# The first loads of an FFT convolution kernel are reordered and held, and its second transform gets a filler and a split first step

**Profiler page.** One profiled execution on the slowest core, in us unless ns is written; L12 is line 12 of the kernel. 1 busy time (PEld: TensorE's weight loads), 2 busy tenths in 40 slices (PEclk: granted clock), 3 DMA queues, 4 the chain that ended last, 5 costly groups with the idle time before them and its releaser, 6 DMA issues.

```text
span 1663.9 us, 27012 instructions
## 1 busy us (share of the span) xinstructions
PE 1644.2 (99%) x9545; PEld 1582.7 (95%) x9545; DVE 1340.6 (81%) x2109; ACT 1191.5 (72%) x2265; POOL 481.6 (29%) x261
## 2 busy tenths in 40 slices
PE   8999999999999999999999999999999999999999
PEld 7899888888799999999999999999999999999998
DVE  5756899999788888888887888878888788887886
ACT  2344667677577777777777777777777777777776
POOL 0000000000034333344333444434444334443333
PEclk9999999999999999999999999999999999999999
DMA  7979689996602111111111211111111211112100
GB/s 213 288 240 289 188 231 298 291 276 181 176 25 65 46 45 45 51 58 45 45 45 53 62 45 45 45 57 52 45 45 45 62 53 45 45 45 63 45 20 15
DMA packets 158926, 167.66 MB, mean 101 GB/s; under 512 B 10440, under 2 KB 136936, under 8 KB 158792
## 3 DMA queue, kind: packets, MB, share of 16 engines
q1 hardware_dynamic: 158272, 165.75, 33.8%
q10 hardware_dynamic: 520, 0.18, 0.0%
HBM read 115.10 MB, written 50.79 MB: 100 GB/s over the span
## 4 chain that ended last, share of the span: by engine, by line
PE 95%; DVE 2%; DMA 2%; ACT 1%; issue 1%; ACTq 0%; SPq 0%; DVEq 0%
PE f_ps L629 11%; PE f_ps L631 11%; PE o_ps L646 11%; PE o_ps L644 11%; PE o_ps L645 11%; PE f_ps L630 11%; PE a_ps L540 7%; PE b_ps L596 4%; PE x_ps L565 4%; PE x_ps L566 4%; PE x_ps L567 4%; PE y_ps L620 3%; PE y_ps L619 3%; PE a_ps L524 1%; PE r_ps L514 1%
## 5 line engine op out<-in xcount | busy, mean ns | idle before, releaser
L906 DVE SCALAR_TENSOR_TENSOR gf<-ng,oma,f_ps 128x390 f32<-128x390 f32 x1024 | 611.7, 619 | 161.3 <-ACT ng L753 153.6
L504 POOL TENSOR_TENSOR gl<-gf,gh 128x780 fp32r<-128x780 f32 x255 | 481.0, 1886 | 865.7 <-ACT gh L757 865.7
L753 ACT ACTIVATE ng<-f_ps 128x390 f32<-128x390 f32 x1024 | 501.6, 491 | 204.3 <-PE f_ps L631 190.0
L757 ACT ACTIVATE gh<-gf 128x780 fp32r<-128x780 f32 x512 | 438.7, 857 | 73.1 <-DVE gf L906 68.6
L629 PE MATMUL f_ps<-zh,wa 128*128 128x390 f32 x1024 | 354.1, 346 | 1.9 <-DVE zl L896 1.9
L644 PE MATMUL o_ps<-gh,wa 128*128 128x390 f32 x1024 | 349.0, 341 | 2.7 <-DVE gl L911 1.5
L646 PE MATMUL o_ps<-gh,wa 128*128 128x390 f32 x1024 | 347.8, 340 | 0.0
L631 PE MATMUL f_ps<-zh,wa 128*128 128x390 f32 x1024 | 347.7, 340 | 0.0
L645 PE MATMUL o_ps<-gl,wa 128*128 128x390 f32 x1024 | 346.5, 338 | 0.0
L630 PE MATMUL f_ps<-zl,wa 128*128 128x390 f32 x1024 | 346.1, 338 | 0.0
L911 DVE TENSOR_TENSOR gl<-gf,gh 128x780 fp32r<-128x780 f32 x257 | 250.0, 973 | 67.7 <-ACT gh L757 59.7
(11 more groups left out here) (61 smaller groups left out, 1840.8 us busy)
## 6 DMA issues: line engine op xcount, KB each, us to landing
xvb<-in_xv SPq DMA_DIRECT2D x64, 392.0 KB
fm<-dft SPq DMA_DIRECT2D x91, 256.0 KB, 3.5
bd<-Bs SPq DMA_DIRECT2D x90, 256.0 KB, 3.7
pq<-bd SPq DMA_DIRECT2D x122, 182.0 KB
spill<-sp_sb SPq DMA_DIRECT2D x72, 192.0 KB, 4.1
A<-spill SPq DMA_DIRECT2D x36, 384.0 KB, 5.0
xgb<-in_xg SPq DMA_DIRECT2D x64, 195.0 KB, 2.9
out<-ob SPq DMA_DIRECT2D x64, 195.0 KB, 2.0
```

The lines of the kernel that those rows point to most:

```text
L504: pool.tensor_tensor(gl[:, p % GP, :, 0:W], gf[p % FP][:, :, 0:W], gh[:, p % GP, :, 0:W].bitcast(F32), ALU.subtract).then_inc(gl_pool, 1)
L753: act.activation(ng[:, q % NR, 0:W], f_ps[:, q % FR, 0:W], ACT.Relu, scale=-1.0).then_inc(ng_ready, 1)
L757: act.activation(gh[:, p % GP, :, 0:W], gf[p % FP][:, :, 0:W], ACT.Copy).then_inc(gh_ready, 1)
L906: dve.scalar_tensor_tensor(gf[p % FP][:, q % 2, 0:W], ng[:, q % NR, 0:W], oma[:, j:j + 1], f_ps[:, q % FR, 0:W], ALU.mult, ALU.add).then_i ...
```

**Starting point.**

| what | value |
|---|---|
| time, median of 3 runs | 1667.13 us (1663.13 to 1667.97) |
| the profiled execution: its time, its span | 1665.7 us, 1663.9 us |
| TensorE matmuls busy | 1644.2 us (99%) |
| VectorE busy | 1340.6 us (81%) |
| ScalarE busy | 1191.5 us (72%) |
| chain that ended last, TensorE's share | 95% |

**Task.**

```python
batch, seq, d_model, filter_order = 2, 12480, 128, 64
d_ff = 2048
h_filt = (np.maximum(pos_emb @ w1, 0.0) @ w2) * np.exp(-0.01 * np.arange(S))[:, None]
u = x * v
Uf = np.fft.rfft(u, n=2 * S, axis=1)
Hf = np.fft.rfft(h_filt, n=2 * S, axis=0)
y = np.fft.irfft(Uf * Hf[None], n=2 * S, axis=1)[:, :S, :]
z = (x * y).reshape(B * S, D)
h = z @ w_in
g = np.maximum(h, 0.0) + alpha * np.minimum(h, 0.0)
return g @ w_out
```

**Modification.** On SyncE's queue, the second x, v load waits until the second `pos` tile has landed, and all later ones until the first x, v has landed. On ScalarE's queue the broadcast of the window is issued second instead of fourth. VectorE multiplies the first x and v before it waits for the window. Ahead of the second transform TensorE waits for the first table and runs five matmuls whose result nobody reads. The first step of that transform no longer waits for the low part at its beginning: its four matmuls on the high part are put first, the two on the low part last.

```diff
--- before.py
+++ after.py
@@ -346,7 +346,9 @@
             sp.dma_start(d1[:, :], dft1).then_inc(d1_loaded, 16)
             load_pos(1)
             load_x(0)
+            sp.wait_ge(pos_loaded[1], 16)
             load_x(1)
+            sp.wait_ge(xv_loaded[1], 16)
             load_pos(2)
             load_x(2)
             load_pos(3)
@@ -558,6 +560,10 @@
                 first_transform(i)
             pe.wait_ge(im_loaded, 16)
             pe.wait_ge(s_evac, NGR)
+            pe.wait_ge(fm_loaded[0], 16)
+            for _ in range(5):
+                pe.matmul(b_ps[:, 0, :, :].rearrange("q r n -> q (r n)")[:, 0:512], fm[:, 0, 0, 0, :], fm[:, 0, :, :, :].rearrange("q h r n -> q (h r n)"),
+                          start=True, stop=True)
 
             def product(ps, matrix, data, start, stop):
 
@@ -569,7 +575,8 @@
             def products(k):
                 p, f = k % 2, k % TABLES
                 pe.wait_ge(fm_loaded[f], (k // TABLES + 1) * 16)
-                pe.wait_ge(al_ready, k + 1)
+                if k:
+                    pe.wait_ge(al_ready, k + 1)
                 if k >= 2:
                     pe.wait_ge(p_done, 2 * (k - 1))
                 cos, sin = [[fm[:, f, h, r, :] for h in range(2)] for r in range(2)]
@@ -577,6 +584,17 @@
                 re, im_ = [[a[:, p, r, :] for a in (Ah, Al)] for r in range(2)]
                 x_re, x_im = x_ps[:, p, 0, 0:NSIG], x_ps[:, p, 1, 0:NSIG]
                 only_real = k in (0, K1 - 1)
+                if k == 0:
+                    pe.wait_ge(ah_ready, 1)
+                    pe.matmul(x_re, cos[0], re[0], start=True, stop=False)
+                    pe.matmul(x_re, cos[1], re[0], start=False, stop=False)
+                    pe.wait_ge(fneg_ready, 1)
+                    pe.matmul(x_im, neg[0], re[0], start=True, stop=False)
+                    pe.matmul(x_im, neg[1], re[0], start=False, stop=False)
+                    pe.wait_ge(al_ready, 1)
+                    pe.matmul(x_re, cos[0], re[1], start=False, stop=True)
+                    pe.matmul(x_im, neg[0], re[1], start=False, stop=True).then_inc(x_ready, 1)
+                    return
                 product(x_re, cos, re, True, only_real)
                 if not only_real:
                     product(x_re, sin, im_, False, True)
@@ -665,9 +683,9 @@
         @block.scalar
         def _(act):
             act.dma_start(w1d[:, :], w1).then_inc(w1_loaded, 16)
+            act.dma_start(winb[:, :], winj.partition_broadcast(ROWS)).then_inc(win_loaded, 16)
             act.dma_start(w2d[:, :], w2).then_inc(w2_loaded, 16)
             act.dma_start(wina[:, 0:1], wins).then_inc(win_loaded, 16)
-            act.dma_start(winb[:, :], winj.partition_broadcast(ROWS)).then_inc(win_loaded, 16)
             act.wait_ge(zeroed, 1)
             act.activation(table_sb[0:ROWS, 0:1], lead[0:ROWS, 0:1], ACT.Relu)
 
@@ -781,8 +799,6 @@
 
         @block.vector
         def _(dve):
-            dve.wait_ge(win_loaded, 16 * 2)
-
             def filter_window(m):
                 dve.wait_ge(h_ready, m + 1)
                 spot = slice(m * TOK, (m + 1) * TOK)
@@ -807,10 +823,10 @@
                 dve.tensor_copy(sp_sb[:, n % 3, :, g * G:(g + 1) * G],
                                 a_ps[:, psum_of(i), :, KEPT * 4:NP].rearrange("q j k -> q k j")).then_inc(s_evac, 1)
 
+            gate_in(0)
+            dve.wait_ge(win_loaded, 16 * 2)
             for m in range(TILES):
                 filter_window(m)
-                if m == 0:
-                    gate_in(0)
                 if m <= PAIRED:
                     gate_in(m + 1)
                 for i in groups_of(m):
```

**Predicted.** TensorE was taken as full outside two short stretches, so savings before 180 us should reach the end: 1667.1 - 4.5 - 1.5 = 1661.1 us. Predicted 1661.0 us, range 1657.0 to 1665.5.

**Outcome.** Change in run time: -0.22%.

| | before | after |
|---|---|---|
| median | 1665.14 us (17 runs) | 1661.19 us (17 runs, 1659.08 to 1665.49) |
| ratio, 95% interval | | 0.9978 (0.9972 to 0.9985) |
| profiled execution: time, span | 1665.7 us, 1663.9 us | 1662.8 us, 1661.0 us |

The change makes the kernel faster by 0.22%, which is 3.7 us (2.5 to 4.7 us by the interval). The forecast started from a median of three runs, 1667.13 us; that of 17 runs is 2.0 us lower. Of the forecast gain of 6.1 us, 3.7 came.

The account below looks back on a forecast made before the run.

Parts of the forecast that it names:

- the first stretch: Kernel start, up to the first transform and second filter tile: starting them sooner, at about 9 and 10 us, saves 4.5 us.
- The second stretch: Beginning of the second transform: filler and high part first close TensorE's 2.59 us gap and keep full clock, saving 1.5 us.
- The other side: Both stretches: early groups lack x and v, and the filler runs at half clock; costs 1 to 2 us, giving 1668.5 us.

**Why the prediction was right in direction and time, and too large in gain.**

**What was right.** The first x, v product stood behind the broadcast window and one filter tile in VectorE's program, and TensorE stood idle for it. With that order alone changed, the kernel took 1663.42 us against 1665.25 us (ratio 0.9985, 0.9977 to 0.9994). With all edits of the first stretch (order, broadcast window issued sooner, x and v loads held) the ratio was 0.9985 too (0.9974 to 0.9995). This is the main cause of the measured gain: VectorE multiplies the first x and v before it waits for the window, and the order alone brings about 2.5 of the 3.7 us (1.0 to 3.8 by the interval). The estimate that the transform would start at about 9 us and the second filter tile at about 10 was met: 9.25 and 10.60 us, against 11.87 and 14.59.

**What was too large: the gain of the first stretch, taken as 4.5 us.** All its edits together measured about 2.5 us. The prediction said that loads held back would eat some of the lead, and counted too little for what a full queue takes. At the matmuls of the fourth filter tile (tile 3) the lead over the kernel before was 5.8 us; then TensorE waited 2.63 us for tile 4 of `pos`, and 3.1 us were left. Holding the loads is not what caused the wait: with the two waits that hold the x and v loads taken out it was 2.63 us again, and the ratio 0.9971 (0.9960 to 0.9983). Nor is it only the order on the queue. With that tile loaded two loads sooner the wait moved on to tile 5, shortened to 1.19 us, and the ratio stayed at 0.9979. The DMA share between 12 and 20 us was 0.96 to 0.98 after the change, and 0.95 to 0.99 with the tile sooner. An engine that starts 5 us earlier on queues that are already this busy runs into them. That bandwidth is the limit there is argued from these rows; no run with less traffic was made.

**The second error: one trace's clock was taken for the kernel's.** In the trace that the prediction read, the granted clock was 0.50 for 6.8 us from 11.8 us on. The kernel with the edits of the second transform alone has the very same code up to 155 us; it showed 3.4 us of it, and was 2.07 us ahead when the first high part was split. Against that trace the whole change leads by 4.1 us at filter tile 3 (14.90 against 18.99) and by 1.4 us at tile 4 (20.75 against 22.15). The same holds at the second transform: 6.8 us at half clock in the trace that was read, 3.4 us in the two others with the old code there, and from the split of the first high part to VectorE's second sum 10.71 against 9.60 us. So part of what the trace seemed to offer was the draw of one execution.

At equal time at half clock the early edits are worth less than their ratios say. With 3.4 us of it each, the kernel with VectorE's order alone split the first high part at 161.67 us and the one with the old start at 162.32, 0.65 us apart. With 6.8 us each, the kernel with all edits of the start stood at 163.42 and the kernel before at 164.39, 0.97 us apart. The rest of the roughly 2.5 us would then have to come from a clock that falls less often or for less time when TensorE's idle gaps change. That is argued from one trace each, and not shown. The runs point the same way. The mean granted clock moved from 0.9963 (28 runs of the kernel before) to 0.9985 (17 runs after); the 28 are not the runs that the change was timed against, and 19 more of the kernel before, on another chip, gave 0.9955. As a loss, (one minus the clock) times the span, the 28 and the 17 runs have 6.2 and 2.5 us. Among runs of one kernel (the 28, and the 19), 1 us more of this loss goes with 0.59 and 0.44 us of time. By that slope the better clock goes with 1.6 to 2.2 of the 3.7 us; this is a correlation, not an experiment. The Trainium skill (TensorE: Matmul & The Clock Gate, Part 1) says that one kernel shows different numbers of slow matmuls at its start from run to run; the traces here show the like behind an idle gap, with 6.8 and 3.4 us for the same code.

The draw has a third place, which neither the prediction nor the pair of traces shows. The prediction took TensorE as full elsewhere, by its reading from 20 to 40 us. But between the second and the third stage, near 440 us, TensorE idles 2.2 to 2.5 us in every trace, in code that the change leaves alone. The clock stayed at 1.00 behind it in four traces (the kernel before and after among them), fell for 3.4 us in one and for 6.8 us in three. The first matmul behind the gap and the first one that reads `gh`, in the kernel before and with the edits of the second transform alone, one fence each:

```profile
446.12 0.43 PE L619 MATMUL y_ps<-d,bb 91*128 91x98 f32 x2 [2.20 <-issue]
...
454.54 0.45 PE L644 MATMUL o_ps<-gh,wa 128*128 128x390 f32 x1 [0.53 <-DVE gl L911]
```

```profile
442.54 0.72 PE L635 MATMUL y_ps<-d,bb 91*128 91x98 f32 x2 [2.49 <-issue]
...
453.07 0.45 PE L660 MATMUL o_ps<-gh,wa 128*128 128x390 f32 x1 [0.53 <-DVE gl L927]
```

From one to the other it is 8.42 us at full clock and 10.53 with 6.8 us at half clock. A draw of 2.1 us, as large as the gain of the second transform, so comes on top in each execution, and a lead read near 160 us says little about the end of that execution: this kernel was 3.6 us ahead at 442.54 and 1.5 us ahead by the spans.

**The second stretch, taken as 1.5 us, fits the traces.** From the split of the first high part to VectorE's second sum (`Y` of the second frequency), the kernels without its edits took 9.60 to 10.71 us and those with them 8.49 to 8.51 us, so 1.1 to 2.2 us are saved in the traces. In the time it is hardly seen: its edits alone gave 0.9996 (0.9986 to 1.0007), and adding them to those of the start moves 0.9985 to 0.9978; that is 0.7 and 1.2 us, neither clear of noise. The prediction put its effect down to filler and split alike. The traces part them: without the filler, but with the high parts first, the stretch took 8.75 us. Beginning on the high part is worth 9.60 - 8.75 = 0.85 us, both with 3.4 us at half clock, and the filler 0.24 us. With the filler the clock stayed at 1.00 there in four traces of four, and without it fell to 0.50 in four of four; as the same idling near 440 us was followed by a fall in four of eight, this speaks for the filler and does not prove it. The filler stands in front of the products that it protects, and with it left out the ratio was again 0.9978.

**The other side.** The case that the change costs 1 to 2 us, by loads too late for early groups and a filler at half clock, did not come: TensorE's longest wait for a load behind the early start was 2.6 us, paid from a lead of 5.8, and the filler ran at full clock.

**The time itself.** 1661.0 us was forecast and 1661.19 measured, but on another base: 1667.13 us was the median of three runs, and 17 give 1665.14. A gain of 6.1 us from the first and one of 3.7 to 4.0 from the second end at the same place. The agreement of the times is partly luck.

**What stays open.** In the profiled pair the lead of 5.4 us at frequency 23 had shrunk to 3.0 us at frequency 85. From 23 to 70 the trace after took 144.2 us, and the seven others, with the same code there, 139.9 to 141.7 us. In that stretch ScalarE waits for stores to DRAM. The windows of the kernel before and after, one fence each, and one long wait after:

```profile
240.00:380.00 140.00, 138.33 (x654) 114.06 (x653) 129.18 (x202) 101.83 (x252) 0.20 (x1) 1.00 0.97 285
```

```profile
240.00:380.00 140.00, 136.18 (x641) 111.75 (x640) 126.56 (x200) 99.20 (x248) 0.20 (x1) 1.00 0.95 277
```

```profile
325.72 0.60 ACT L731 ACTIVATE Bs<-b_ps 128x512 f32<-128x512 f32 x1 [3.04 <-DMA bd<-Bs]
```

As no other trace shows it, it looks like a matter of that execution and not a price of the change; it was not tested.

**What to carry to other kernels.**

When an engine's program puts work whose input is there behind work whose input is late, change the order first: by the best estimates one such swap gave here as much as all edits of the start together. Before counting an early start in full, look at the DMA share right behind it: here it was 0.96 to 0.98, and 2.6 of 5.8 us of lead turned into a wait a few tiles on. And when the size of a gain is read from stretches at half clock, read them in more than one execution, also at places that the change does not touch. Take the base from many runs, because the scatter of one kernel (4 to 9 us between its fastest and slowest run here) is larger than such a gain.

**What the runs showed of the hardware that was not expected.**

- Where the clock fell between 8 and 450 us, it stayed at 0.50 for 3.4 us or twice that, and for the same code once 3.4 and once 6.8 us; in the traces of the whole change and of the tile loaded sooner it did not fall before 430 us. The length of the gap alone did not decide it. Idling of 1.60 us ahead of the second transform (without the filler) was followed by a fall, and idling of 1.60 us at 7.44 us, in the trace of the whole change, was not. The wait of 2.63 us for tile 4 of `pos` was followed by one without the holds and not with them. Ahead of the third stage, where all eight kernels have the same code, the clock fell after 2.27, 2.30, 2.31 and 2.49 us of idling and not after 2.20, 2.29, 2.32 and 2.33.
- One idle gap could cost twice: after the wait for `pos` in the kernel without the holds, eight matmuls that take 1.41 us took 2.30.
- The 49 KB broadcast of the window, issued at 2.39 us in the kernel before, landed at 9.84 us, while x and v loads were on the other queue. The Trainium skill (DMA: Bandwidth & Descriptors, Rules for kernel authors) says that queues of several engines share the same 16 DMA engines and bring no bandwidth. The runs fit that: with the broadcast issued at 1.19 us instead, ahead of `w2d`, TensorE waited 1.60 us for `w2d` until 7.44 us, where before it needed no wait for it at 6.15.
